# Loads of the first units one by one on two DMA queues, with weight splits and the activation add moved to other steps

## The chip, the cores and the metric

The kernel runs on one core of one Trainium2 chip. The metric is device time in microseconds (us) of one execution; the time given is the median of three runs. One further execution was profiled, and all rows come from it. Engines: TensorE (PE, with its weight loads PEld), VectorE (DVE), ScalarE (ACT), GpSimd (POOL), and SyncE (SP), which only issues DMAs here.

## The reference

Windowed attention over 2 x 576 tokens with 8 heads of 64 columns, then a feed-forward layer with softplus, then four dense experts weighted by gates.

```python
scores = q @ k.T / 8, kept where 0 <= i - j < 64, softmax over j      # per batch and head
x = attn @ v                                                          # 1152 x 512
h = x @ w_in                                                          # 512 -> 2048
g = np.maximum(h, 0.0) + np.log1p(np.exp(-np.abs(h)))
x = g @ w_out                                                         # 2048 -> 512
p = domain_probs / (domain_probs.sum(-1, keepdims=True) + 1e-09)
out = sum(p[:, e:e + 1] * (np.maximum(x @ w1[e], 0) @ w2[e]) for e in range(4))   # 512 -> 1024 -> 512
```

## The kernel before

**Units.** Attention is cut into 24 units. A unit is 192 query rows (three windows of 64) of one pair of heads. Two units make a group g, whose data lie in one slot: queries and keys of both (1280 columns, 640 for each unit) and then the values of both (768 columns). Groups 0 to 2 go into the slots of unit_in, 3 and 4 into a spare area (part), later groups into freed slots. For each unit u: scores(u) on TensorE (three matmuls of 128 x 128, float32, two records each in the trace); masked_scores(u) on VectorE (adds the mask, takes the maximum of each row, three pieces); softmax_exp(u) on ScalarE (three exponentials with row sums); row_inverse(u) on VectorE, for units 2 to 8 with the small addition add_eps(u) done by GpSimd; the normalising on VectorE up to unit 10, on GpSimd from unit 11; transpose_probs(u) on TensorE; copy_pT(u) on ScalarE; weigh_values(u) on TensorE; x_high(u) on ScalarE and x_low(u) on VectorE, which split the result into two float32r parts.

**The two-part products.** A matmul operand is a high part, rounded to float32r, and a low part, the difference. Each product is three matmuls (high x high, low x high, high x low). So every weight is split too: the high part by a copy on ScalarE or VectorE, the low part (wa_lo for the up weights, wb_lo for the down weights) by a subtraction on VectorE or GpSimd.

**The up and down steps.** After the first units, step k (0 to 47) has TensorE do up(k): hidden tile f = k mod 8 of a chunk of 384 tokens, 12 matmuls. In the same step it does the transposes of unit k + 8, the scores of unit k + 10, down_width(k - 3) (12 matmuls) and weigh_values(k + 8). Four pieces of up for tiles 0 and 1 (start_up) are put among the last units ahead of step 0. In the first chunk up(f) waits for wa_hi and wa_lo to reach f + 1. ScalarE's step k has the absolute value, exponential and logarithm of tile k. VectorE's step k has the maxima of unit k + 10, rounded, hidden_low of the tile before, relu_ln, the row inverse, x_low of unit k + 8, activation (the add that joins the parts; it waits for GpSimd's subtraction lost), and then the splits of weights that stand in its tables.

**The tables.** FIRST_SPLIT = {4: 0, 5: 1, 7: 2, 8: 3, 9: 4} gives, for a unit of the first ten, the tile of the first up weights whose high part VectorE casts behind the normalising of that unit (up_high). GpSimd makes the low parts of these tiles in halves (up_low_half), in its own program order between the small additions. LATE_SPLIT = {3: 5, 4: 6, 5: 7} gives for a step k the tile that ScalarE and VectorE split in that step. split_down(k - 2), for wb, follows it in each step from 3 on. From q = 0 on, after step 47, the experts run; the change doesn't touch them.

**Queues.** Every engine runs its instructions in program order. SyncE's order of loads is: unit 0 queries and keys, unit 1 the same, group 1 queries and keys, group 0 values, group 2, group 1 values, group 3, up weights pair 0, group 4, up pair 1, down pair 0, group 5 (waits until unit 1 is weighed), up pair 2 (waits for wa_hi and wa_lo to be 2), and so on. A pair is 512 KB and holds two tiles.

## Time and profile before

| | us |
|---|---|
| median of three runs | 631.67 (631.52 to 632.1) |
| the profiled execution | 631.56 |
| its span, first to last instruction | 629.8 |
| TensorE busy | 621.8 (99%) |
| VectorE / ScalarE / GpSimd busy | 388.0 / 276.7 / 88.9 |

The span is what the trace shows; the rest of the profiled execution's time lies around it. Times of rows count from the start of the span. A row of the timeline gives the start, the duration, the engine, the line, the operation, output and inputs, how many instructions are merged in it and, in brackets, how long the engine was idle before it and what ended that. Matmuls are pipelined, so their rows overlap.

### The profile page before, as it was taken

To read this page: it belongs to the slowest core of one execution; us is meant where nothing else is said; L and a number is where in the kernel's file an instruction comes from. 1 tells how busy PE (TensorE), PEld (TensorE's weight loads), DVE (VectorE), ACT (ScalarE), POOL (GpSimd) and SP (SyncE) were. 2 spreads that over 40 slices of the span, in tenths; PEclk is the share of its full clock that TensorE was granted. 3 is DMA by queue.
4 is the path that set the end of the run, shared out by engine and by line. 5 is a ranking of instruction groups with operands and counts; after the bars stand their busy time and mean duration, and the time that the engine had idled before them with its cause. 6 is when DMAs were issued, how large, how long until landed. Compare 5 with 4: busy or idle time off the path is not lost.

```text
span 629.8 us, 10144 instructions
## 1 busy us (share of the span) xinstructions
PE 621.8 (99%) x3892; PEld 579.0 (92%) x3892; DVE 388.0 (62%) x840; ACT 276.7 (44%) x635; POOL 88.9 (14%) x92
## 2 busy tenths in 40 slices
PE   8999999999999999999999999999999999999998
PEld 7789999999999999998998988988988988988987
DVE  5896674577646588887277277276276376376342
ACT  6986765566445455552342332332332432432410
POOL 2653333323333332000000000000000000000000
PEclk9999999999999999999999999999999999999999
DMA  8814130123100010022102103003003003000012
GB/s 330 348 68 193 69 135 1 35 100 138 64 2 0 1 35 34 1 68 101 35 0 101 34 1 104 31 1 110 25 1 122 12 2 131 4 0 1 1 51 100
DMA packets 10704, 40.78 MB, mean 65 GB/s; under 512 B 1312, under 2 KB 1568, under 8 KB 9376
## 3 DMA queue, kind: packets, MB, share of 16 engines
q1 hardware_dynamic: 10656, 40.13, 17.7%
q8 instruction: 31, 0.51, 0.4%
q14 instruction: 17, 0.14, 0.1%
HBM read 37.77 MB, written 2.36 MB: 64 GB/s over the span
## 4 chain that ended last, share of the span: by engine, by line
PE 94%; ACT 1%; DVE 1%; DMA 1%; issue 1%; SPq 0%; POOL 0%; DVEq 0%; ACTq 0%
PE banks L1123 31%; PE banks L1099 28%; PE banks L1068 16%; PE banks L1048 15%; PE banks L1035 1%; DMA unit_in<-in_units 1%; PE banks L1009 1%; PE banks L1022 1%; ACT prob L498 1%; PE banks L1115 0%; DVE sp_l L734 0%; DVE prob L684 0%; ACT hid_hi L539 0%; ACT probT L507 0%; ACT sp_l L534 0%
## 5 line engine op out<-in xcount | busy, mean ns | idle before, releaser
L1123 PE MATMUL banks<-wb_hi,ehid_hi 128*128 128x512 f32 x284 | 110.5, 389 | 0.0
L1123 PE MATMUL banks<-wb_lo,ehid_hi 128*128 128x512 f32 x284 | 110.5, 389 | 0.0
L1123 PE MATMUL banks<-wb_hi,ehid_lo 128*128 128x512 f32 x284 | 110.5, 389 | 0.0
L431 POOL TENSOR_TENSOR sp_c<-sp_e,sp_c 128x384 f32<-128x384 f32 x48 | 63.6, 1324 | 135.3 <-DVE sp_c L720 135.3
L862 DVE SCALAR_TENSOR_TENSOR part<-banks,gate,part 128x512 f32<-128x512 f32 x62 | 46.6, 751 | 54.0 <-PE banks L1123 54.0
L1099 PE MATMUL banks<-T_lo,aop_hi 128*128 128x288 f32 x256 | 75.6, 295 | 0.0
L1099 PE MATMUL banks<-T_hi,aop_lo 128*128 128x288 f32 x256 | 75.6, 295 | 0.0
L1099 PE MATMUL banks<-T_hi,aop_hi 128*128 128x288 f32 x256 | 75.3, 294 | 0.0
L1068 PE MATMUL banks<-hid_hi,wb_hi 128*128 128x384 f32 x192 | 65.8, 342 | 0.8 <-DVE wb_lo L672 0.7
L1048 PE MATMUL banks<-xy_hi,wa_hi 128*128 128x384 f32 x192 | 66.3, 345 | 0.0
L1068 PE MATMUL banks<-hid_hi,wb_lo 128*128 128x384 f32 x192 | 64.3, 335 | 0.0
L1068 PE MATMUL banks<-hid_lo,wb_hi 128*128 128x384 f32 x192 | 64.3, 335 | 0.0
L1048 PE MATMUL banks<-xy_hi,wa_lo 128*128 128x384 f32 x192 | 64.2, 335 | 0.0
L1048 PE MATMUL banks<-xy_lo,wa_hi 128*128 128x384 f32 x192 | 64.2, 334 | 0.0
L1123 PEld LDWEIGHTS banks<-wb_hi,ehid_lo 128*128 128x128 f32 x284 | 53.3, 188 | 11.1
L1123 PEld LDWEIGHTS banks<-wb_lo,ehid_hi 128*128 128x128 f32 x284 | 53.3, 188 | 10.8
L1123 PEld LDWEIGHTS banks<-wb_hi,ehid_hi 128*128 128x128 f32 x284 | 53.3, 188 | 10.8
L1099 PE MATMUL banks<-B_hi,aop_lo 128*128 128x288 f32 x192 | 56.7, 295 | 0.0
L1099 PE MATMUL banks<-B_lo,aop_hi 128*128 128x288 f32 x192 | 56.6, 295 | 0.0
L1099 PE MATMUL banks<-B_hi,aop_hi 128*128 128x288 f32 x192 | 56.4, 294 | 0.0
L522 ACT ACTIVATE sp_e<-banks 128x384 f32<-128x384 f32 x48 | 23.5, 489 | 75.0 <-PE banks L1048 75.0
L570 ACT ACTIVATE kept<-banks 128x576 f32<-128x576 f32 x16 | 10.4, 651 | 90.9 <-PE banks L1099 90.9
(106 smaller groups left out, 1247.5 us busy)
## 6 DMA issues: line engine op xcount, KB each, us to landing
unit_in<-in_units SPq DMA_DIRECT2D x8, 1024.0 KB, 6.3
raw_a<-in_w SPq DMA_DIRECT2D x16, 512.0 KB, 3.3
raw_b<-in_w SPq DMA_DIRECT2D x16, 512.0 KB, 3.3
raw_a<-in_w_in SPq DMA_DIRECT2D x8, 512.0 KB, 6.0
raw_b<-in_w_out SPq DMA_DIRECT2D x8, 512.0 KB, 4.2
part<-in_units SPq DMA_DIRECT2D x2, 1024.0 KB, 12.1
out_dram<-part SPq DMA_DIRECT2D x8, 256.0 KB, 2.0
unit_in<-in_units SPq DMA_DIRECT2D x2, 384.0 KB, 7.7
```

Source lines behind the costliest of these rows:

```text
L431: pool.tensor_tensor(sp_c[:, s, :], sp_e[:, s, :], sp_c[:, s, :], ALU.subtract).then_inc(lost_done, 1)
L498: e = act.activation(prob[:, u % 3, w, :], prob[:, u % 3, w, :], ACT.Exp, bias=negmax[:, u % 3, w:w + 1], scale=-1.0, accum_out=rowsum[:, ...
L522: act.activation(sp_e[:, s, :], up_bank(i - 1)[:, 0:CH], ACT.Abs).then_inc(abs_done, 1)
L570: act.activation(kept[i][:, :, :], Z[i], ACT.Copy).then_inc(p1_copied, 1)
L862: dve.scalar_tensor_tensor(out=acc[:, T, :], in0=TOKEN_BANKS[T], scalar=gate[:, T, e:e + 1], in1=acc[:, T, :], op0=ALU.mult, op1=ALU.add). ...
L1009: m = pe.matmul(score_bank(u)[:, P * w:P * w + P], q_slots[s][:, u % 2, w, :], k_slots[s][:, u % 2, WIN * w:WIN * w + P], start=True, stop ...
L1022: m = pe.transpose(pT_bank(u)[:, P * w:P * w + P], prob[:, u % 3, w, :], ident[:, :])
L1035: m = pe.matmul(o_bank(u)[D * h:D * h + D, WIN * w:WIN * w + WIN], v_slots[s][:, w, c:c + D], probT[:, u % 2, w, WIN * h:WIN * h + WIN], s ...
L1048: m = pe.matmul(bank[:, 0:CH], wa[a][:, f, k, :], xy[x][:, c, k, :], start=(k == 0 and i == 0), stop=(k == KT - 1 and i == 2))
L1068: m = pe.matmul(sums[t][:, 0:CH], wb[a][:, f, P * t:P * t + P], hid[x][:, f, :], start=(f == 0 and i == 0), stop=(f == FT - 1 and i == 2))
L1099: m = pe.matmul(into[:, s, :], aop[a][:, i, row, k, :], bop[name][b][:, k, HC * s:HC * s + HC], start=(fresh and k == 0 and j == 0), stop= ...
L1123: m = pe.matmul(TOKEN_BANKS[T], ehid[x][:, i, P * T:P * T + P], wb[a][:, f, :], start=(i == 0 and j == 0), stop=(i == 3 and j == 2))
```

## The change

- SyncE issues unit 0, unit 1 (queries and keys, 320 KB each), values of group 0, queries and keys of group 2, values of group 1, group 3, values of group 2, and then as before. ScalarE issues queries and keys of units 2 and 3, ahead of its table load. The scores of units 0 to 3 wait for a semaphore each.
- The three score matmuls of unit 0 go into three banks, and VectorE takes each as it comes (first_scores).
- FIRST_SPLIT moves tiles 0 and 1 from units 4 and 5 to units 5 and 6; GpSimd's order of halves follows, and its halves of wb wait until unit 10 is normalised.
- LATE_SPLIT becomes {2: 5, 5: 6, 6: 7}.
- VectorE's activation of steps 0 to 2 moves from the end of its step to behind the maxima of the next.

```diff
--- before.py
+++ after.py
@@ -32,7 +32,8 @@
 N_WARM = 8
 SLOTS = 3
 EARLY = 2
-SPLIT_GROUPS = 2
+SPLIT_GROUPS = 3
+SINGLE = 4
 Q_COLS = 2 * 3 * P
 K_COLS = 2 * (UNIT + WIN)
 UNIT_QK = 3 * P + UNIT + WIN
@@ -210,6 +211,10 @@
         def score_bank(u):
             return ps_score[u % 2 if u < ALT_SCORED else 0]
 
+        def score_block(u, w):
+            bank = (score_bank(0), ps[1], ps[2])[w] if u == 0 else score_bank(u)
+            return bank[:, P * w:P * w + P]
+
         def pT_bank(u):
             return ps[3] if u < ALT_UNITS and u % 2 else ps_pT
 
@@ -240,14 +245,15 @@
         raw_a_in = [sem(f"raw_a_in{j}") for j in range(2)]
         raw_b_in = [sem(f"raw_b_in{j}") for j in range(2)]
         unit_landed = [sem(f"unit_landed{i}") for i in range(SLOTS + EARLY)]
-        scores_landed = [sem(f"scores_landed{g}") for g in range(SPLIT_GROUPS)]
-        first_unit_landed = sem("first_unit_landed")
+        scores_landed = sem("scores_landed")
+        unit_scores_landed = [sem(f"unit_scores_landed{u}") for u in range(SINGLE)]
         gate_in = sem("gate_in")
         out_sent = sem("out_sent")
         warm_zero = sem("warm_zero")
         consts = sem("consts")
         score_done = sem("score_done")
         negmax_done = sem("negmax_done")
+        first_scores = sem("first_scores")
         first_maxima = sem("first_maxima")
         exp_done = sem("exp_done")
         eps_done = sem("eps_done")
@@ -291,9 +297,9 @@
 
 
 
-        FIRST_SPLIT = {4: 0, 5: 1, 7: 2, 8: 3, 9: 4}
+        FIRST_SPLIT = {5: 0, 6: 1, 7: 2, 8: 3, 9: 4}
         EPS_AHEAD = range(2, SCORED - 1)
-        LATE_SPLIT = {3: 5, 4: 6, 5: 7}
+        LATE_SPLIT = {2: 5, 5: 6, 6: 7}
 
         def f32(ap):
             return ap.bitcast(F32)
@@ -318,8 +324,12 @@
 
             QK = Q_COLS + K_COLS
 
+            def unit_queries_keys(u):
+                cols = slice(UNIT_QK * (u % 2), UNIT_QK * (u % 2) + UNIT_QK)
+                sp.dma_start(slots[u // 2][:, cols], units[u // 2][:, cols]).then_inc(unit_scores_landed[u], 16)
+
             def first_queries_keys(g):
-                sp.dma_start(slots[g][:, 0:QK], units[g][:, 0:QK]).then_inc(scores_landed[g], 16)
+                sp.dma_start(slots[g][:, 0:QK], units[g][:, 0:QK]).then_inc(scores_landed, 16)
 
             def first_values(g):
                 sp.dma_start(slots[g][:, QK:SLOT], units[g][:, QK:SLOT]).then_inc(unit_landed[g], 16)
@@ -345,13 +355,13 @@
             def down_in(b):
                 return lambda j: w_out[4 * b + j]
 
-            sp.dma_start(slots[0][:, 0:UNIT_QK], units[0][:, 0:UNIT_QK]).then_inc(first_unit_landed, 16)
-            sp.dma_start(slots[0][:, UNIT_QK:2 * UNIT_QK], units[0][:, UNIT_QK:2 * UNIT_QK]).then_inc(scores_landed[0], 16)
-            first_queries_keys(1)
+            unit_queries_keys(0)
+            unit_queries_keys(1)
             first_values(0)
-            attention_inputs(2)
+            first_queries_keys(2)
             first_values(1)
             attention_inputs(3)
+            first_values(2)
             up_weights(0, up_in(0), (0,))
             attention_inputs(4)
             up_weights(0, up_in(0), (1,))
@@ -447,25 +457,25 @@
                 pool.wait_ge(exp_done, u + 1)
                 pool.tensor_scalar(rowsum[:, u % 3, :], rowsum[:, u % 3, :], EPS, None, ALU.add).then_inc(eps_ahead, 1)
 
-            for u in (2, 3, 4):
+            for u in (2, 3, 4, 5):
                 add_eps(u)
-            for i, unit in enumerate((4, 5, 6, 7)):
-                add_eps(unit + 1)
-                if unit in FIRST_SPLIT:
+            for i, unit in enumerate((5, 6, 7, 8)):
+                if unit + 1 in EPS_AHEAD:
+                    add_eps(unit + 1)
+                if i < 2:
                     pool.wait_ge(wa_hi, FIRST_SPLIT[unit] + 1)
                 else:
                     pool.wait_ge(norm_done, unit + 1)
                 up_low_half(i // 2, i % 2)
-            for i, unit in zip(range(len(FIRST_SPLIT) - 1, 2 * len(FIRST_SPLIT) - 2), (8, 9, 9, 9)):
-                pool.wait_ge(norm_done, unit + 1)
-                if i == 4:
-                    pool.wait_ge(wa_hi, 3)
-                elif i == 6:
-                    pool.wait_ge(wa_hi, 4)
+            for i in range(4, 8):
+                pool.wait_ge(norm_done, SCORED)
+                if i % 2 == 0:
+                    pool.wait_ge(wa_hi, i // 2 + 1)
                 up_low_half(i // 2, i % 2)
             for k in range(STEPS):
                 lost(k // FT, k % FT)
                 if k == 0:
+                    pool.wait_ge(norm_done, SCORED + 1)
                     pool.wait_ge(wb_hi, 1)
                     down_low_half(0)
                     down_low_half(1)
@@ -478,6 +488,9 @@
         @block.scalar
         def _(act):
 
+            for u in (2, 3):
+                cols = slice(UNIT_QK * (u % 2), UNIT_QK * (u % 2) + UNIT_QK)
+                act.dma_start(slots[u // 2][:, cols], units[u // 2][:, cols]).then_inc(unit_scores_landed[u], 16)
             act.preload_act_table_set("natural_log_exp_and_others")
 
             def split_up(b, f):
@@ -674,14 +687,19 @@
 
             def masked_scores(u):
 
-                dve.wait_ge(score_done, u + 1)
+                if u > 0:
+                    dve.wait_ge(score_done, u + 1)
                 if u >= 3:
                     dve.wait_ge(pT_done, u - 2)
                 c, half, _ = unit_place(u)
                 first = (2 * c + half) % 3 == 0
                 for w in range(3):
                     m = 0 if first and w == 0 else 1
-                    e = dve.tensor_tensor_reduce(prob[:, u % 3, w, :], score_bank(u)[:, P * w:P * w + P],
+                    if u == 0 and w < 2:
+                        dve.wait_ge(first_scores, w + 1)
+                    elif u == 0:
+                        dve.wait_ge(score_done, 1)
+                    e = dve.tensor_tensor_reduce(prob[:, u % 3, w, :], score_block(u, w),
                                                  mask[:, m, :], -SCALE, BIG, ALU.add, ALU.min,
                                                  negmax[:, u % 3, w:w + 1])
                     if u == 0 and w < 2:
@@ -892,6 +910,8 @@
                 n, f = k // FT, k % FT
                 if k + SCORED < N_UNITS:
                     masked_scores(k + SCORED)
+                if 0 < k <= LAG:
+                    activation((k - 1) // FT, (k - 1) % FT)
                 if k < LAG:
                     rounded(n, f)
                     relu_ln(n, f)
@@ -909,7 +929,8 @@
                         row_inverse(k + SCORED)
                     if k + WEIGHED < N_UNITS:
                         x_low(k + WEIGHED)
-                activation(n, f)
+                if k >= LAG:
+                    activation(n, f)
                 if n >= 1 and f == LAG - 1:
                     for t in range(KT):
                         first_out(n - 1, t)
@@ -997,17 +1018,19 @@
         def _(pe):
             def scores(u):
                 s = slot_of(u // 2)
-                if u == 0:
-                    pe.wait_ge(first_unit_landed, 16)
+                if u < SINGLE:
+                    pe.wait_ge(unit_scores_landed[u], 16)
                 elif u < 2 * SPLIT_GROUPS:
-                    pe.wait_ge(scores_landed[u // 2], 16)
+                    pe.wait_ge(scores_landed, 16)
                 else:
                     pe.wait_ge(unit_landed[s], arrived(u // 2))
                 if u >= 2:
                     pe.wait_ge(negmax_done, last_of_score_bank(u))
                 for w in range(3):
-                    m = pe.matmul(score_bank(u)[:, P * w:P * w + P], q_slots[s][:, u % 2, w, :],
+                    m = pe.matmul(score_block(u, w), q_slots[s][:, u % 2, w, :],
                                   k_slots[s][:, u % 2, WIN * w:WIN * w + P], start=True, stop=True)
+                    if u == 0 and w < 2:
+                        m.then_inc(first_scores, 1)
                 m.then_inc(score_done, 1)
 
             def transpose_probs(u):
```

VectorE's program, at the ends of steps 5 and 6. In it, sp_l<-sp_l,sp_c is the activation add of the step, wa_lo a late split, wb_lo the split of a down weight. Before:

```order
177 L712 TENSOR_TENSOR xy_lo<-banks,xy_hi 128x192 [waits x_hi]
178 L734 TENSOR_TENSOR sp_l<-sp_l,sp_c 128x384 [waits bank_read,lost_done]
179 L667 TENSOR_TENSOR wa_lo<-raw_a,wa_hi 128x512 [waits wa_hi,wa_lo]
180 L672 TENSOR_TENSOR wb_lo<-raw_b,wb_hi 128x512 [waits wb_hi]
...
192 L712 TENSOR_TENSOR xy_lo<-banks,xy_hi 128x192 [waits x_hi]
193 L734 TENSOR_TENSOR sp_l<-sp_l,sp_c 128x384 [waits bank_read,lost_done]
194 L672 TENSOR_TENSOR wb_lo<-raw_b,wb_hi 128x512 [waits wb_hi]
```

The same two places in the changed kernel:

```order
176 L730 TENSOR_TENSOR xy_lo<-banks,xy_hi 128x192 [waits x_hi]
177 L752 TENSOR_TENSOR sp_l<-sp_l,sp_c 128x384 [waits bank_read,lost_done]
178 L680 TENSOR_TENSOR wa_lo<-raw_a,wa_hi 128x512 [waits wa_hi,wa_lo]
179 L685 TENSOR_TENSOR wb_lo<-raw_b,wb_hi 128x512 [waits wb_hi]
...
191 L730 TENSOR_TENSOR xy_lo<-banks,xy_hi 128x192 [waits x_hi]
192 L752 TENSOR_TENSOR sp_l<-sp_l,sp_c 128x384 [waits bank_read,lost_done]
193 L680 TENSOR_TENSOR wa_lo<-raw_a,wa_hi 128x512 [waits wa_hi,wa_lo]
194 L685 TENSOR_TENSOR wb_lo<-raw_b,wb_hi 128x512 [waits wb_hi]
```

Before, the wa_lo row of step 5 is tile 7, the last of the first block, and step 6 has none; now step 5 has tile 6 and step 6 has tile 7, and the splits of the steps 3 and 4 are gone (tile 5 stands in step 2).

GpSimd's program behind the sums of the first units, before; wa_lo rows are halves of tiles, rowsum rows the small additions, the last row is half of wb_lo:

```order
16 L448 TENSOR_SCALAR rowsum<-rowsum 128x3 [waits exp_done] x3
17 L435 TENSOR_TENSOR wa_lo<-raw_a,wa_hi 128x256 [waits wa_hi]
18 L448 TENSOR_SCALAR rowsum<-rowsum 128x3 [waits exp_done]
19 L435 TENSOR_TENSOR wa_lo<-raw_a,wa_hi 128x256 [waits wa_hi]
20 L448 TENSOR_SCALAR rowsum<-rowsum 128x3 [waits exp_done]
21 L435 TENSOR_TENSOR wa_lo<-raw_a,wa_hi 128x256 [waits norm_done]
...
29 L442 TENSOR_TENSOR wb_lo<-raw_b,wb_hi 128x256 [waits wb_hi]
```

And in the changed kernel:

```order
16 L458 TENSOR_SCALAR rowsum<-rowsum 128x3 [waits exp_done] x4
17 L445 TENSOR_TENSOR wa_lo<-raw_a,wa_hi 128x256 [waits wa_hi]
18 L458 TENSOR_SCALAR rowsum<-rowsum 128x3 [waits exp_done]
19 L445 TENSOR_TENSOR wa_lo<-raw_a,wa_hi 128x256 [waits wa_hi]
20 L458 TENSOR_SCALAR rowsum<-rowsum 128x3 [waits exp_done]
21 L445 TENSOR_TENSOR wa_lo<-raw_a,wa_hi 128x256 [waits norm_done] x2
...
27 L452 TENSOR_TENSOR wb_lo<-raw_b,wb_hi 128x256 [waits wb_hi,norm_done]
```

One more unit's addition stands ahead of every half: the second half of tile 0 (row 19) came behind the addition for unit 6 and now comes behind that for unit 7.

## Rows read from the trace of the kernel before

**Rows 1.** Busy time by stretch: stretch, length, each engine's busy time (instructions), clock, DMA.

```profile
15.00:20.00 5.00, 4.61 (x60) 3.82 (x59) 4.82 (x25) 4.90 (x22) 1.91 (x4) 1.00 1.02 411
...
20.00:50.00 30.00, 27.72 (x234) 25.57 (x235) 26.00 (x94) 24.85 (x83) 18.07 (x21) 1.00 0.52 200
50.00:629.00 579.00, 577.05 (x3500) 538.54 (x3498) 349.25 (x676) 237.56 (x494) 65.47 (x52) 1.00 0.14 48
```

**Rows 2.** Timeline, end of step 5: unit 13's value product to VectorE's splits.

```profile
53.80 0.57 PE L1035 MATMUL banks<-probT,unit_in 128*64 128x64 f32 x12
54.30 0.45 PE L1048 MATMUL banks<-xy_hi,wa_hi 128*128 128x384 f32 x1
...
54.41 0.33 ACT L514 ACTIVATE xy_hi<-banks 128x192 fp32r<-128x192 f32 x1 [0.36 <-PE banks L1035]
...
54.78 0.36 DVE L712 TENSOR_TENSOR xy_lo<-banks,xy_hi 128x192 fp32r<-128x192 f32 x1 [0.31 <-ACT xy_hi L514]
55.05 0.73 DVE L734 TENSOR_TENSOR sp_l<-sp_l,sp_c 128x384 f32<-128x384 f32 x1
55.71 0.68 DVE L667 TENSOR_TENSOR wa_lo<-raw_a,wa_hi 128x512 fp32r<-128x512 f32 x1
```

**Rows 3.** Timeline, end of step 6: the first matmul of up(7), VectorE's last two.

```profile
60.19 0.45 PE L1048 MATMUL banks<-xy_hi,wa_hi 128*128 128x384 f32 x1
...
60.95 0.74 DVE L734 TENSOR_TENSOR sp_l<-sp_l,sp_c 128x384 f32<-128x384 f32 x1
61.61 0.68 DVE L672 TENSOR_TENSOR wb_lo<-raw_b,wb_hi 128x512 fp32r<-128x512 f32 x1
```

**Rows 4.** Timeline, SyncE: issue of unit 1 and of units 2 and 3.

```profile
1.16 0.42 SPq L349 DMA_DIRECT2D unit_in<-in_units  x1
...
1.63 0.42 SPq L322 DMA_DIRECT2D unit_in<-in_units  x1
```

**Rows 5.** DMA issues of the first 7.6 us: size each, median us to landing.

```profile
unit_in<-in_units SPq DMA_DIRECT2D x2, 320.0 KB, 3.9
unit_in<-in_units SPq DMA_DIRECT2D x1, 640.0 KB, 6.0
```

**Rows 6.** Timeline: scores 0 and 1, first exponential of unit 2, scores 4.

```profile
4.61 1.73 PE L1009 MATMUL banks<-unit_in 128*128 128x128 f32 x12
...
9.52 0.39 ACT L498 ACTIVATE prob<-prob,negmax 128x128 f32<-128x128 f32 x1
...
11.08 0.94 PE L1009 MATMUL banks<-unit_in 128*128 128x128 f32 x6 [0.27 <-DMA unit_in<-in_units]
```

**Rows 7.** Timeline, 20 to 46 us: the relay between the engines.

```profile
20.21 0.42 PE L1048 MATMUL banks<-xy_hi,wa_hi 128*128 128x384 f32 x1
...
20.61 0.73 POOL L435 TENSOR_TENSOR wa_lo<-raw_a,wa_hi 128x256 fp32r<-128x256 f32 x1
...
22.01 0.28 DVE L684 CUSTOM_DVE_ANT_0 prob<-banks,mask 128x128 f32<-128x128 f32 x1
...
23.35 0.33 SPq L333 DMA_DIRECT2D raw_a<-in_w_in  x1
...
23.76 0.85 POOL L435 TENSOR_TENSOR wa_lo<-raw_a,wa_hi 128x256 fp32r<-128x256 f32 x1 [0.49 <-DVE prob L705]
...
26.77 0.80 DVE L870 CAST wa_hi<-raw_a 128x512 fp32r<-128x512 f32 x1 [0.98 <-DMA raw_a<-in_w_in]
...
29.52 1.42 POOL L442 TENSOR_TENSOR wb_lo<-raw_b,wb_hi 128x256 fp32r<-128x256 f32 x2
29.54 0.74 DVE L694 TENSOR_SCALAR rowsum<-rowsum 128x3 f32<-128x3 f32 x1 [0.34 <-ACT prob L498]
...
31.41 0.55 PE L1022 MATMUL banks<-ident,prob 128*128 128x128 f32 x3 [0.86 <-DVE prob L705]
...
45.65 0.41 PE L1068 MATMUL banks<-hid_hi,wb_hi 128*128 128x384 f32 x1 [0.71 <-DVE wb_lo L672]
```

**Rows 8.** One line's instructions to 60 us: shortest, median and longest in ns.

```profile
L694 DVE TENSOR_SCALAR rowsum<-rowsum x10: 160/170/736, 7.5 to 60.0; 128x3 f32<-128x3 f32 x10
```

## The prediction

> **What bounds the kernel now.** I read the busy time by stretch first. From 50 us on TensorE works 577.05 of 579.00 us, and between 20 and 50 us 27.72 of 30 [rows 1]. So the kernel has two regimes. Up to about 46 us TensorE is fed by a relay of ScalarE, VectorE, GpSimd and the loads, and only the moment at which it becomes full counts. After that every microsecond that TensorE waits is lost for good, and every moved instruction that hands it an operand has to be held against the place where TensorE asks for it. In the timeline the change of regime is the first matmul of the down step of tile 1, at 45.65 us, which waited 0.71 us for VectorE's wb_lo [rows 7]. The profiled run took 631.56 us against a span of 629.8 us; the median of the runs is 631.67. I add what the span gains or loses to 631.67.
>
> **Part 1, the late splits, decides the sum.** The low half of weight tile f of the first block (wa_lo, f 0 to 7) must be there when up(f) starts on TensorE, since up waits for wa_lo >= f + 1 in the first chunk. VectorE's step k works on the output of up(k), so it runs behind TensorE, and a split that ends step k can only serve up(k + 1) or later. LATE_SPLIT was {3: 5, 4: 6, 5: 7}: every tile was split two steps before its use. It becomes {2: 5, 5: 6, 6: 7}: tile 5 is split three steps ahead, but tile 6 only in step 5 and tile 7 only in step 6, one step before their use. The trace tells whether one step is enough. Step 5 of VectorE: TensorE weighs the values of unit 13 from 53.80 to 54.37, ScalarE copies the result (x_high) at 54.41, VectorE's x_low follows at 54.78, the activation add at 55.05, and then the split of a weight tile at 55.71, for 0.68 us, to 56.39 [rows 2]. That split is tile 7 today and tile 6 in the changed kernel. But TensorE starts up(6) at 54.30 [rows 2]. It will find wa_lo at 6 and wait 56.39 + 0.03 - 54.30 = 2.12 us. VectorE can't be earlier: the add stands behind x_low in its order, and x_low hangs on the same value product of TensorE that directly precedes up(6). So the wait is counted from TensorE's own clock and no lead of VectorE shortens it. Step 6 has the same form: the add at 60.95 and after it the next split at 61.61 [rows 3]. There stands today the split of wb; in the changed kernel the split of tile 7 comes first, and takes 0.68 us [rows 2] to 62.29. TensorE wants up(7) at 60.19 [rows 3]. The wait is 62.29 + 0.03 - 60.19 = 2.13 us, and the wait before it doesn't pay it, since all of step 6 hangs on TensorE's products of that step. Together 4.25 us, both behind 45.65 us, where nothing gives them back. What is queued behind the waiting up: the next transposes, scores, down step and value product, so everything. The split of tile 5 in step 2 lies long before up(5) and costs VectorE 0.68 us there that it saves in step 3; that is in part 3.
>
> **Part 2, the loads and the first units.** Queries and keys of unit 0 were issued first, those of unit 1 at 1.16 us (320 KB each, 3.9 us to landing in the middle: 5.1 us), those of units 2 and 3 together at 1.63 us (640 KB, 6.0 us: 7.6 us) [rows 4, 5]. Now ScalarE issues units 2 and 3 at the same time as SyncE issues 0 and 1, on a second queue. The bytes of all four were 1280 KB by 7.6 us before. If the queues don't slow each other, unit 1 stays at 5.1 us; if they share evenly, it lands with the last of the four, 7.6 us. I take 6.8 us, nearer the second, since all four are issued within one microsecond. The Trainium skill speaks against this change: "DMA: Bandwidth & Descriptors", section "Queues, rings and completion order", has each DMA engine go round robin between the queues it has work for, and another section of that page says that issuing from a second engine saves issue time alone. No row of this trace has two busy queues. By that rule unit 1 would land at about 7.6 us and the sum would be 0.8 us higher.
>
> The price of a late unit 1: VectorE's maxima of unit 1 stand ahead of the normalising of unit 0, so all hangs on it. Today scores 0 and 1 end at 4.61 + 1.73 = 6.34 and the exponentials of unit 2 start at 9.52, 3.2 us later, with about 0.3 us of slack in between [rows 6]. With unit 1 at 6.8 us its scores (0.9 us) end at 7.7 and the exponentials of unit 2 start at 7.7 + 2.9 = 10.6, which is 1.1 us late. The load of unit 4 (group 2) today stops TensorE for 0.27 us at 11.08 [rows 6]; its queries and keys now go without its values and ahead, so this wait goes, and 0.8 us of lateness remains. The new one-by-one start of unit 0 (three banks, a count per window) helps nothing then, because unit 1 is late behind it. ScalarE is busy 4.90 us of the 5 from 15 to 20 us [rows 1], so it carries the lateness on unchanged to unit 7. The two DMA issues on ScalarE lie ahead of its table load, in time where it has nothing else: 0.
>
> **Part 3, the relay from 20 to 46 us.** The splits of tiles 0 and 1 move one unit later on VectorE, and their low halves on GpSimd with them. The second half of tile 0 now takes the slot that a half has at 20.61 (0.73 us), behind the sum of unit 7. TensorE asks for it at 20.21 [rows 7]. So this wait is new: 20.61 + 0.73 = 21.34, plus 0.8 of lateness, is 22.14 in place of 20.21. Behind it stand scores 9, whose maxima start 1.47 us later in a chain without slack, at 23.6 in place of 22.01, 1.6 late [rows 7]. The last half of tile 1 then takes the slot behind the normalising of unit 8 (23.76 for 0.85 us today), and ends at 26.2. SyncE's load of the next weights waits for it: issued at 26.3 in place of 23.35, so the cast that waited for this load at 26.77 comes at 29.7, 2.9 late [rows 7]. Now the gains. GpSimd's half of wb ran at 29.52 while VectorE's tiny add at 29.54 took 0.74 us, and an operation of that kind takes 0.17 [rows 7, 8]; the normalising behind it was held up too, by less, so I put both at 0.8 us, and the new wait for normalised unit 10 keeps GpSimd away. The Trainium skill, "GPSIMD Engine Reference", section "Specifications", has VectorE and GpSimd share their memory interfaces; the trace agrees, with the 0.74 us. So the transposes of unit 10, today at 31.41, or 4.64 us after the cast, come 3.8 us after 29.7, at 33.5: 2.1 late. From there TensorE needed 14.24 us to 45.65, of which 0.71 was the wait for wb_lo [rows 7]. The activation add is moved behind the next maxima, so that ScalarE gets these sooner and VectorE waits less for GpSimd, and tile 5 leaves step 3. Bounds: 14.24 us if nothing is gained, 13.53 if that wait goes, and somewhat less if smaller waits go with it. I take 13.4: 46.9, which is 1.25 late. With unit 1 at 5.1 us the same chain gives about 0.4 us early, with unit 1 at 7.6 us about 2.0 late. I take 1.1.
>
> **Sum:** 4.25 + 1.1 = 5.35 us, 631.67 + 5.35 = 637.0.
>
> **Rivals.** (a) The second queue doesn't slow units 0 and 1. For it: the transfers are small and SyncE's come first; against it: nothing in the trace shows that the DMA engines give one queue precedence. Then 631.67 + 4.25 - 0.4 = 635.5. (b) Not slower: the split of tile 6 ends before up(6) is asked for, so part 1 falls away. It decides at 54.30 us: a split done by then costs nothing. It would need VectorE's step 5 to be 2.1 us ahead of where its own x_low allows, so only a wrong reading of the step numbers makes it true. Then the time is 631.67 - 0.4 to + 1.1, taken as 631.5. (c) The relay gains more than I think: the front end comes 1.5 us early and only part of one wait remains, 633. (d) The waits cost more than they last, because 2.1 us is over twice the wait at 31.41 (0.86) [rows 7], and the granted clock, 1.00 or 2.4 GHz in these stretches [rows 1], may fall; that would give 638 to 640.
>
> **Chances.** Forecast 0.55, (a) 0.28, (b) 0.05, (c) 0.04, (d) 0.08. The range takes in the forecast with its bounds (5.35 - 1.0 and + 0.8), (a) down to 634.5, and the lower part of (d): 634.5 to 638.5. A measurement of this kernel tells 0.2% (1.3 us) from no change: faster 0.03, same 0.05, slower 0.92.
>
> **What would show it.** In the profile of the changed kernel TensorE's first up matmul of tiles 6 and 7 each shows about 2.1 us of idle time before it, released by VectorE's subtraction into wa_lo, in the stretch from 54 to 66 us, and nowhere between 70 us and the end anything new. The landing of unit 1 shows as the start of the fourth score matmul: 5.2 us would be (a), 6.8 to 7.6 the forecast. TensorE's idle time at the first up matmul near 21 to 22 us, released by GpSimd, shows part 3, and the first down matmul of tile 1 lies between 45.2 and 47.7 us. The prediction is wrong if the two waits are under 1.5 us each, or if that down matmul is over 1.5 us from 46.8.

## The result and the profile after

| | median us (range) | mean granted clock |
|---|---|---|
| before | 631.57 (631.37 to 632.1) | 1.000 |
| changed | 643.12 (640.08 to 643.73) | 1.000 in the profiled execution, 0.989 to 0.997 in the five others |

The ratio is 1.0172, with a 95% interval of 1.015 to 1.0194: 11.6 us slower, where 5.3 were forecast. The changed kernel's executions differ with their clock: 640.08 at 1.000, 641.13 at 0.997, 643.0 and 643.25 at 0.994, 643.67 and 643.73 at 0.989. The profile is of the first, with a span of 638.3 us against 629.8. So two things need an explanation: the 8.5 us between the spans, and the 3.0 us between the profiled execution and the median.

The late end of the profile first. These rows of TensorE and VectorE answer to [rows 2, 3]:

```profile
59.91 0.68 DVE L680 TENSOR_TENSOR wa_lo<-raw_a,wa_hi 128x512 fp32r<-128x512 f32 x1
60.69 0.41 PE L1071 MATMUL banks<-xy_hi,wa_hi 128*128 128x384 f32 x1 [2.12 <-issue]
67.99 0.68 DVE L680 TENSOR_TENSOR wa_lo<-raw_a,wa_hi 128x512 fp32r<-128x512 f32 x1
68.77 0.41 PE L1071 MATMUL banks<-xy_hi,wa_hi 128*128 128x384 f32 x1 [2.13 <-issue]
```

TensorE's first matmul of up(6) and of up(7) follows VectorE's split into wa_lo. The waits are 2.12 and 2.13 us, as forecast. "issue" in the brackets names no releaser, so the split is recognised by its place: it ends at 60.59, and the matmul starts 0.1 us later. From 120 to 629 us TensorE works 508.95 of 509.00 us, so nothing is added or given back there:

```profile
120.00:629.00 509.00, 508.95 (x2998) 475.10 (x2998) 307.56 (x536) 197.66 (x369) 44.76 (x33) 1.00 0.13 43
```

The early end, answering to [rows 4 to 7], by the timeline of all engines. The last row is the change of regime, the first down matmul of tile 1:

```profile
0.71 0.89 ACTq L493 DMA_DIRECT2D unit_in<-in_units  x2
0.72 0.86 SPq L329 DMA_DIRECT2D unit_in<-in_units  x2
...
5.94 1.65 PE L1030 MATMUL banks<-unit_in 128*128 128x128 f32 x6 [1.12 <-DMA unit_in<-in_units]
...
12.79 0.39 ACT L511 ACTIVATE prob<-prob,negmax 128x128 f32<-128x128 f32 x1
...
24.05 0.41 PE L1071 MATMUL banks<-xy_hi,wa_hi 128*128 128x384 f32 x1 [0.83 <-issue]
...
25.52 0.29 DVE L702 CUSTOM_DVE_ANT_0 prob<-banks,mask 128x128 f32<-128x128 f32 x1 [0.66 <-PE banks L1030]
...
28.20 0.33 SPq L343 DMA_DIRECT2D raw_a<-in_w_in  x1
...
31.57 0.52 DVE L888 CAST wa_hi<-raw_a 128x512 fp32r<-128x512 f32 x1 [1.96 <-DMA raw_a<-in_w_in]
...
35.08 0.55 PE L1045 MATMUL banks<-ident,prob 128*128 128x128 f32 x3
...
48.15 0.52 PE L1045 MATMUL banks<-ident,prob 128*128 128x128 f32 x3 [1.06 <-DVE xy_lo L730]
...
49.83 0.41 PE L1091 MATMUL banks<-hid_hi,wb_hi 128*128 128x384 f32 x1 [0.49 <-DVE wb_lo L685]
```

| place | before | forecast | after | later by |
|---|---|---|---|---|
| exponentials of unit 2 start | 9.52 | 10.6 | 12.79 | 3.27 |
| maxima of unit 9 | 22.01 | 23.6 | 25.52 | 3.51 |
| SyncE issues the next up weights | 23.35 | 26.3 | 28.20 | 4.85 |
| VectorE's cast of them | 26.77 | 29.7 | 31.57 | 4.80 |
| transposes of unit 10 | 31.41 | 33.5 | 35.08 | 3.67 |
| first down matmul of tile 1 | 45.65 | 46.9 | 49.83 | 4.18 |

4.18 and 4.25 make 8.43 of the 8.5 us between the spans. The forecast had 1.1 in place of 4.18. Unit 0 itself started at 5.94 in place of 4.61, and unit 1 like this:

```profile
8.05 1.22 PE L1030 MATMUL banks<-unit_in 128*128 128x128 f32 x4 [0.46 <-DMA unit_in<-in_units]
```

### The profile page after: what moved, and what is told of

It reads as the page before. It is cut to its first block, busy times and chain, and to the rows that moved or that the text cites. A ratio compares the mean times of both kernels' runs of the same rounds, so it can differ in the third digit from the quotient of the medians.

```text
span 638.3 us, 10147 instructions
## 1 busy us (share of the span) xinstructions
PE 624.6 (98%) x3892; PEld 581.1 (91%) x3892; DVE 388.0 (61%) x840; ACT 276.4 (43%) x635; POOL 88.3 (14%) x92
## 4 chain that ended last, share of the span: by engine, by line
PE 92%; DVE 3%; issue 2%; ACT 1%; DMA 1%; POOL 0%; SPq 0%; DVEq 0%; ACTq 0%; POOLq 0%
PE banks L1146 30%; PE banks L1122 28%; PE banks L1091 16%; PE banks L1071 15%; PE banks L1030 1%; DMA unit_in<-in_units 1%; PE banks L1058 1%; DVE prob L702 1%; PE banks L1045 1%; ACT prob L511 1%; PE banks L1138 0%; DVE hid_lo L757 0%; DVE sp_l L752 0%; DVE xy_lo L730 0%; POOL wa_lo L445 0%
```

## The experiments

A name with a_ is the changed kernel with something undone or added, with b_ the kernel before with something added. In a_late_back, a_warm and the c_ kernels tiles 6 and 7 are split in the steps that they had before, and only tile 5 stays in step 2. The c_ kernels also have one queue of loads, and the d_ kernels have tile 5 back in step 3 too. In the table, "above" is the median minus that of the kernel before in the same session, and the last column is the start of the first down matmul of tile 1 in the profiled execution.

| kernel | median | above | ratio, 95% | tile 1 down |
|---|---|---|---|---|
| changed | 643.12 | 11.55 | 1.015 to 1.0194 | 49.83 |
| b_late | 638.6 | 6.6 | 1.0086 to 1.013 | 46.49 |
| b_late_short | 636.65 | 4.6 | 1.0064 to 1.0097 | 46.55 |
| b_late_fill | 636.48 | 4.9 | 1.005 to 1.0091 | 46.59 |
| a_late_back | 635.13 | 3.1 | 1.004 to 1.007 | 49.27 |
| a_one_queue | 639.21 | 7.2 | 1.0099 to 1.0141 | 46.83 |
| a_warm | 635.48 | 3.1 | 1.0028 to 1.0064 | 48.77 |
| a_fill | 639.46 | 7.9 | 1.0104 to 1.0135 | 49.28 |
| b_act_queue | 633.97 | 2.0 | 1.002 to 1.0046 | 48.07 |
| c_base | 633.45 | 1.0 | 1.0009 to 1.003 | 46.95 |
| c_act_undone | 633.21 | 0.8 | 1.0007 to 1.0027 | 48.98 |
| c_first_undone | 632.32 | -0.1 | 0.9987 to 1.0005 | 46.45 |
| d_late3 | 631.33 | -0.7 | 0.9986 to 1.0011 | 45.02 |
| d_late3_act | 631.8 | -0.2 | 0.9991 to 1.0011 | 46.06 |
| d_loads_only | 632.07 | 0.0 | 0.9991 to 1.0008 | 45.90 |

### The late splits alone, and undone

b_late, on the kernel before:

```diff
-        LATE_SPLIT = {3: 5, 4: 6, 5: 7}
+        LATE_SPLIT = {2: 5, 5: 6, 6: 7}
```

> The kernel before with only LATE_SPLIT changed to {2: 5, 5: 6, 6: 7}. Theory 'wait of up': the two waits ahead of up(6) and up(7) are 2.12 and 2.13 us here too and the start is as before, so about 631.6 + 4.3 = 635.9 us, with at most 0.3 us either way from tile 5's split in step 2. Rival 'the waits lower the clock': the same two waits, but the time of most executions is 2 to 4 us above the span that the waits explain, 638 to 640 us, with a mean granted clock below 1.

a_late_back, on the changed kernel:

```diff
-        LATE_SPLIT = {2: 5, 5: 6, 6: 7}
+        LATE_SPLIT = {2: 5, 4: 6, 5: 7}
```

> The changed kernel with LATE_SPLIT {2: 5, 4: 6, 5: 7}, so that tiles 6 and 7 are split in the steps they had before. Theory 'wait of up': both waits of 2.1 us vanish, the late front end (the first down matmul of tile 1 at 49.8 in place of 45.65 us) stays: 635.8 us in the undisturbed case. Rival 'front end lowers the clock': the scatter of 2 to 4 us over 640 seen in the changed kernel stays as well, 636 to 640 us. Rival 'the waits lower the clock': no scatter.

b_late has the two waits: up(6) and up(7) start like this.

```profile
57.36 0.66 PE L1048 MATMUL banks<-xy_hi,wa_hi 128*128 128x384 f32 x1 [2.12 <-issue]
...
66.85 0.41 PE L1048 MATMUL banks<-xy_hi,wa_hi 128*128 128x384 f32 x1 [2.12 <-issue]
```

But 2 x 2.12 is 4.24 us, and the median is 6.6 above. The spans of the two profiles, 637.9 against 629.8 us, differ by 8.1. Of this 0.84 lies ahead of tile 1's down matmul (46.49 against 45.65), where TensorE waited for the load of a later unit:

```profile
19.46 0.94 PE L1009 MATMUL banks<-part 128*128 128x128 f32 x6 [0.88 <-DMA part<-in_units]
```

The profile before has no wait there. The edit isn't the cause, since it changes nothing ahead of step 2, and b_late_short, the same up to step 5, has no such wait. That run is as late at tile 1 (46.55) by another load, with a wait of 1.58 us at 8.55 where before has 1.30 at 7.64. So it is scatter of the loads' landing between executions. What is left is 8.1 - 0.84 - 4.24 = 3.0 us behind the waits. The table of windows of b_late (busy time of PE, PEld, DVE, ACT, POOL, then the granted clock, DMA share, GB/s) shows where it went:

```profile
56.00:60.00 4.00, 2.64 (x8) 2.67 (x9) 1.86 (x4) 0.65 (x2) 0.24 (x1) 0.63 0.27 79
60.00:64.00 4.00, 4.00 (x26) 3.87 (x25) 1.85 (x9) 2.85 (x10) 0.77 (x1) 0.94 0.79 318
64.00:68.00 4.00, 1.88 (x19) 1.61 (x18) 2.64 (x7) 1.78 (x6) 1.31 (x2) 0.91 0.01 2
68.00:72.00 4.00, 4.00 (x21) 3.90 (x20) 0.23 (x3) 1.33 (x4) 0.00 (x0) 0.66 0.00 0
```

Behind each wait the granted clock falls for a part of the stretch, and its two levels are 1.2 and 2.4 GHz. The matmuls tell the same: from 57.82 to 60.38 us they start every 0.32 us,

```profile
57.82 0.52 PE L1048 MATMUL banks<-xy_lo,wa_hi 128*128 128x384 f32 x1
58.14 0.52 PE L1048 MATMUL banks<-xy_hi,wa_lo 128*128 128x384 f32 x1
```

where at 2.4 GHz the start to start is 0.17 us, as it is again from 60.61 on. Behind the second wait three matmuls start at the faster pace before the slower one sets in at 67.55. In the profiled execution of the changed kernel the clock stays at 1.00 behind both waits, which there cost only their length:

```profile
60.00:64.00 4.00, 3.31 (x22) 3.31 (x23) 1.19 (x2) 0.93 (x3) 0.00 (x0) 1.00 0.39 135
...
68.00:72.00 4.00, 3.23 (x22) 3.23 (x23) 1.27 (x3) 0.90 (x4) 0.00 (x0) 1.00 0.00 0
```

The pace bears this out, with 0.17 us from start to start right behind the first wait:

```profile
60.94 0.34 PE L1071 MATMUL banks<-xy_lo,wa_hi 128*128 128x384 f32 x1
61.11 0.34 PE L1071 MATMUL banks<-xy_hi,wa_lo 128*128 128x384 f32 x1
```

a_late_back has no wait behind 49.27, and its four executions all have a clock of 1.000.

### A shorter wait, and no idle time at all

b_late_short puts the splits of steps 5 and 6 ahead of the activation's addition:

```diff
+                if k in (5, 6):
+                    dve.wait_ge(wa_lo, LATE_SPLIT[k])
+                    split_up(0, LATE_SPLIT[k])
                 activation(n, f)
...
-                if k in LATE_SPLIT:
+                if k == 2:
```

> As b_late (before with the late splits alone: waits 2.12 and 2.12 us, first matmuls after them at a granted clock of 0.66 to 0.94 of full speed for some 12 us, 638.6), but in steps 5 and 6 the split stands ahead of the activation's addition, so that TensorE waits about 1.46 us twice in place of 2.12. If the clock falls after these waits as well, 2.9 + 2.4 above before: 637. If it holds, the waits alone count: 2.9 above before, 634.5 or less. If the waits are hidden, as no theory here has it, the time of before.

The waits came out at 1.79 us each, not 1.46, because VectorE now waits 0.23 us for ScalarE's high part of the tile first:

```profile
56.29 0.69 DVE L667 TENSOR_TENSOR wa_lo<-raw_a,wa_hi 128x512 fp32r<-128x512 f32 x1 [0.23 <-ACT wa_hi L485]
...
57.09 0.41 PE L1051 MATMUL banks<-xy_hi,wa_hi 128*128 128x384 f32 x1 [1.79 <-ACT wa_hi L485]
...
66.38 0.41 PE L1051 MATMUL banks<-xy_hi,wa_hi 128*128 128x384 f32 x1 [1.79 <-ACT wa_hi L485]
```

The time is 4.6 above, of which the waits are 3.58. The clock fell after 1.79 us as well: 0.70 in 56 to 60, 0.59 in 68 to 72 in the profiled execution, and a mean under 1.000 in three of four. But only the profiled execution paid much for it, with 639.26 us. The three others took 636.39 to 636.77, one of them at 1.000, so the median of four says little of what the clock costs after the shorter waits.

b_late_fill and a_fill keep the late splits and their delay, but TensorE works during it. The 12 matmuls go into the bank of the coming product, which overwrites it:

```diff
+                if s in (6, 7):
+                    pe.wait_ge(bank_read, before_in_bank(s))
+                    for _ in range(12):
+                        pe.matmul(up_bank(s)[:, 0:CH], wa[0][:, s - 1, 0, :], xy[0][:, 0, 0, :], start=True, stop=True)
```

> b_late (before with the late splits alone, 638.6) with 12 extra matmuls of 384 columns ahead of each of the two first matmuls that wait, into the same bank, which the real product overwrites: TensorE works for 12 x 0.164 = 1.97 us of each 2.12 us that it waited. If the time above the waits (638.6 - 632.0 - 4.25 = 2.4 us) is the granted clock falling because TensorE stood idle, the clock stays at 1.00 in every execution and the time is 635.9 to 636.3. If the late split costs in another way than by the idle time of TensorE (a queue behind VectorE, a bank), the time stays at 638.6 with the clock at 1.00. If the filler runs past the wait, at most 0.2 us more each.

> The changed kernel (643.12; in five of six executions a mean granted clock of 0.989 to 0.997) with the same filler. If the clock was what put most executions above the profiled one (640.08 at a clock of 1.000), all of them lie now at about 640 with a clock of 0.998 or more. If the three microseconds have another source, the median stays at 643.

In b_late_fill the filler stands in the wait's place, the granted clock is 1.00 in every one of the stretches, and the up matmuls behind it start 0.17 us apart at once:

```profile
55.24 2.36 PE L1166 MATMUL banks<-xy_hi,wa_hi 128*128 128x384 f32 x12
57.44 0.41 PE L1048 MATMUL banks<-xy_hi,wa_hi 128*128 128x384 f32 x1
...
57.86 0.33 PE L1048 MATMUL banks<-xy_hi,wa_lo 128*128 128x384 f32 x1
58.03 0.33 PE L1048 MATMUL banks<-xy_hi,wa_hi 128*128 128x384 f32 x1
```

```profile
56.00:60.00 4.00, 4.00 (x26) 3.84 (x25) 1.93 (x4) 0.93 (x3) 0.32 (x1) 1.00 0.23 70
...
68.00:72.00 4.00, 4.00 (x35) 3.68 (x34) 2.41 (x12) 3.64 (x13) 1.62 (x2) 1.00 0.00 0
```

All four executions of b_late_fill have a clock of 1.000, and the time above before falls from 6.6 to 4.9 us. Its profile leaves nothing over: the span is 5.2 us above before's (635.0 against 629.8), tile 1's down matmul is 0.94 us late, and the two delays make 4.25. The changed kernel falls from 11.6 to 7.9 us, and its four executions lie within 639.43 to 639.57, all below its fastest without the filler. The filler adds work and shortens nothing that is waited for. So the 3 us of most executions are shown to be idle time's effect on the clock; the other 0.6 of the 3.6 us are the front, 49.28 at tile 1's down matmul against 49.83. In a_fill the mean clock is still 0.997 in three of four; in the profile that is the front, with 0.86 in 5 to 10 us and 0.80 in 10 to 15 us. The execution at 1.000 took 639.47 and was no faster.

The Trainium skill, "TensorE: Matmul & The Clock Gate", section "The HAM clock gate (the "warmup" mystery)", has the array fall to 1.2 GHz when TensorE has been idle and return to 2.4 GHz after sustained work, and says that the warm-up at the start varies from run to run of one kernel. The traces agree with both levels, and here the fall in mid-kernel varies too: pace 0.32 and 0.17 us, and one kernel with 1.000 in one execution and 0.989 in another.

### The second queue

a_one_queue lets SyncE issue units 2 and 3, right behind 0 and 1:

```diff
-            for u in (2, 3):
-                cols = slice(UNIT_QK * (u % 2), UNIT_QK * (u % 2) + UNIT_QK)
-                act.dma_start(slots[u // 2][:, cols], units[u // 2][:, cols]).then_inc(unit_scores_landed[u], 16)
...
             unit_queries_keys(1)
+            unit_queries_keys(2)
+            unit_queries_keys(3)
```

> The changed kernel with queries and keys of units 2 and 3 issued by SyncE behind those of units 0 and 1, nothing on ScalarE's queue. Theory 'shared queues': unit 0's scores start near 4.6 us and unit 1's follow at once, scores run at 0.14 us a record, the front end is 3 us earlier, about 640.1 - 3.5 = 636.5 us with both waits of up left. Rival 'the relay is what costs': the start is earlier but the first down matmul of tile 1 stays within 1 us of 49.8, 639 to 640 us.

b_act_queue is the kernel before with one edit, the load of queries and keys of group 1 (640 KB) from ScalarE's queue in place of SyncE's:

```diff
-            first_queries_keys(1)
...
+            act.dma_start(slots[1][:, 0:Q_COLS + K_COLS], units[1][:, 0:Q_COLS + K_COLS]).then_inc(scores_landed[1], 16)
             act.preload_act_table_set("natural_log_exp_and_others")
```

> The kernel before with queries and keys of group 1 (640 KB) issued on ScalarE's queue instead of third on SyncE's, nothing else. Theory 'shared queues': units 0 and 1 (SyncE) share the DMA engines with it, unit 0 lands near 5.5 to 5.9 in place of 4.4 us and unit 1 near 7.5 to 8; 1.5 to 3 us slower, 633 to 634.5 us. Rival 'a second queue is free': landing of units 0 and 1 unchanged, 631.6 us.

On one queue unit 0's scores start at 4.61, as before, and unit 1's follow without a wait. Moving one transfer to ScalarE's queue in the kernel before makes unit 0 wait until 6.95:

```profile
4.61 1.78 PE L1029 MATMUL banks<-unit_in 128*128 128x128 f32 x12
```

```profile
6.95 3.92 PE L1009 MATMUL banks<-unit_in 128*128 128x128 f32 x18 [2.34 <-DMA unit_in<-in_units]
```

The DMA tables (KB of each, median us from issue to landing) of a_one_queue, of b_act_queue, and of the changed kernel:

```profile
unit_in<-in_units SPq DMA_DIRECT2D x4, 320.0 KB, 4.5
```

```profile
unit_in<-in_units ACTq DMA_DIRECT2D x1, 640.0 KB, 6.4
unit_in<-in_units SPq DMA_DIRECT2D x2, 320.0 KB, 6.5
```

```profile
unit_in<-in_units ACTq DMA_DIRECT2D x2, 320.0 KB, 6.4
unit_in<-in_units SPq DMA_DIRECT2D x2, 320.0 KB, 6.0
```

The first transfers have no precedence: with 640 KB in the other queue they took 6.5 us where they took 3.9 [rows 5]. The second queue costs 4.3 us in the changed kernel (11.6 against 7.2), 2.1 with the late splits out (3.1 against 1.0), and 2.0 alone. At tile 1's down matmul it is 3.0 us in the changed kernel (49.83 against 46.83); the other 1.3 us lie behind that, where these runs don't part the clock from scatter (a mean of 0.994 to 0.997 in a_one_queue, 0.989 to 1.000 with two queues). The Trainium skill, "DMA: Bandwidth & Descriptors", section "Queues, rings and completion order", has each DMA engine go round robin between queues. The runs agree in direction: neither queue was served first. By that rule unit 1 should have landed at about 7.6 us; it came at 8.0, and the measurement decides.

### Is it the clock in the front, too?

In the changed kernel the scores of units 1 and 2 ran at 0.24 us a record (2.93 us for 12), and those of unit 0 no faster (1.65 us for 6), which is the pace of the lower level, though the column of the granted clock reads 1.00 in 5 to 10 us. a_warm is a_late_back with more work before the first landing:

```diff
-N_WARM = 8
+N_WARM = 12
```

> The changed kernel with LATE_SPLIT {2: 5, 4: 6, 5: 7} (as a_late_back) and 12 warm-up matmuls in place of 8, so that TensorE works until about 5.9 us, when unit 0 lands on the shared queues. Theory 'clock': scores of units 0 to 2 then run at 0.14 us a record (the level of 2.4 GHz) in place of 0.24, unit 1's scores end 0.7 us earlier and the front end gains 0.7 us against a_late_back, 634.4 us. Rival 'landing alone': units 0 and 1 land at 5.9 and 8.0 us anyway and nothing changes, 635.1.

The pace of unit 0's scores went up to 0.14 us a record, and the exponentials of unit 2 moved from 12.25 in a_late_back to 11.74. Still unit 1 waited for its DMA:

```profile
5.84 0.83 PE L1030 MATMUL banks<-unit_in 128*128 128x128 f32 x6
...
8.07 1.60 PE L1030 MATMUL banks<-unit_in 128*128 128x128 f32 x12 [1.40 <-DMA unit_in<-in_units]
```

Tile 1's down matmul came 0.5 us earlier (48.77 against 49.27), and the median is no lower than a_late_back's. So the landing makes most of the front's loss, the pace at most 0.5 us. Why the column reads 1.00 while the pace is halved stays open.

### What is left: halves, addition, tile 5, loads

c_base is the changed kernel on one queue, with LATE_SPLIT {2: 5, 4: 6, 5: 7}.

> The changed kernel with all four loads on SyncE's queue and LATE_SPLIT {2: 5, 4: 6, 5: 7}: what is left is the one-by-one loads, first_scores, FIRST_SPLIT and GpSimd's order, and the moved activation add. The two causes add up in theory: the first down matmul of tile 1 at 46.8 us as in the run with one queue (45.65 before) and no wait of up behind it, 631.6 + 1.2 = 632.8 us. Rival 'the causes overlap': 631.6 us or less.

c_act_undone puts the activation's addition back at the end of its step:

```diff
-                if 0 < k <= LAG:
-                    activation((k - 1) // FT, (k - 1) % FT)
...
-                if k >= LAG:
-                    activation(n, f)
+                activation(n, f)
```

> As c_base, with the activation add of steps 0 to 2 back at the end of its step. Theory 'the moved add costs': GpSimd's subtraction is late, the add ahead of the late split and of x_low delays transposes of unit 12 (idle 1.05 us ahead of them); undone, these come earlier and the first down matmul of tile 1 lies 1 us earlier than in c_base, 631.8 us. My prediction had it the other way: undoing it would cost about 0.8 us, 633.6.

c_first_undone is c_base with the splits of tiles 0 and 1, and GpSimd's halves of them, at their old units:

```diff
-        FIRST_SPLIT = {5: 0, 6: 1, 7: 2, 8: 3, 9: 4}
+        FIRST_SPLIT = {4: 0, 5: 1, 7: 2, 8: 3, 9: 4}
```

> As c_base, with FIRST_SPLIT {4: 0, 5: 1, ...} and GpSimd's order of halves as before (its halves of wb still wait for unit 10). Theory 'the halves one unit later cost': the wait of 0.76 us at the first up matmul for wa_lo vanishes, SyncE's third load of up weights is issued 1.5 us or more earlier, the cast that waits for it too; the first down matmul of tile 1 comes 1 to 1.5 us earlier, 631.5 us. Rival: the wait moves to VectorE's cast of tile 0 behind unit 4 (the load lands at 15.8 us), within 0.3 us of c_base.

The profiled execution of c_act_undone waited 2.31 us for the load of a later unit at 19.77, so its 48.98 in the table says nothing of the edit; the medians do. c_base is 1.0 us above before, c_act_undone 0.8, c_first_undone -0.1. So the halves one unit later cost 1.1 us in the medians (0.5 at tile 1's down matmul, 46.95 against 46.45), and the rest of the change in the front costs nothing in sum. The sum has parts of both signs, as the d_ runs show. c_base has TensorE wait for GpSimd's half and SyncE issue the next load behind it; in c_first_undone the wait is gone, and the same load goes out 0.93 us earlier. The rows of c_base, and then of c_first_undone:

```profile
25.41 0.33 SPq L343 DMA_DIRECT2D raw_a<-in_w_in  x1
25.47 0.41 PE L1070 MATMUL banks<-xy_hi,wa_hi 128*128 128x384 f32 x1 [0.76 <-POOL wa_lo L447]
```

```profile
24.48 0.33 SPq L343 DMA_DIRECT2D raw_a<-in_w_in  x1
...
44.76 0.52 PE L1045 MATMUL banks<-ident,prob 128*128 128x128 f32 x3 [1.09 <-DVE xy_lo L730]
```

The last row is a wait that the forecast did not have: TensorE waits 1.09 us at the transposes of unit 12, for VectorE's x_low. It stands in the changed kernel too (1.06 us at 48.15). The d_ runs ask whether the split of tile 5 in step 2 makes it. d_late3 is c_first_undone with the split in step 3:

```diff
-        LATE_SPLIT = {2: 5, 4: 6, 5: 7}
+        LATE_SPLIT = {3: 5, 4: 6, 5: 7}
```

> As the run without the later halves (one queue, GpSimd's three later halves of the first weight block in their old places, span 630.5), but the split of tile 5 goes back from step 2 to step 3. In that run TensorE waited 1.09 us for the low part of unit 12 ahead of its transposes. If the split put into step 2 makes that wait, it goes, the first down matmul of tile 1 comes at about 45.4 in place of 46.45, and the time is about 631.3. If the wait comes from the later load of the next weight block, it stays and so does the time, 632.3.

d_late3_act is d_late3 with the addition back, as in c_act_undone.

> As d_late3 with the activation's addition back at the end of its step: the kernel before with the loads one by one on one queue, the scores of units 0 and 1 taken apart, and the low halves of the second weights waiting for unit 10. If the moved addition gives nothing, as its undoing alone showed (633.21 against 633.45), the time is that of d_late3, 631 to 632; if it gives the 0.3 to 0.5 us for which TensorE waits at the down matmul of tile 1, 0.3 to 0.5 more.

d_loads_only is d_late3_act without the new wait of GpSimd:

```diff
-                    pool.wait_ge(norm_done, SCORED + 1)
```

> The kernel before with the loads of units 0 to 3 one by one on one queue and the scores of units 0 and 1 taken apart, and nothing else. If only what follows the loads loses the time, this is not slower than before and may be up to 0.5 us faster (631.1 to 631.6). If the loads themselves cost, since queries and keys of units 2 and 3 land later than in one transfer of 640 KB, it is slower by the 0.3 to 1 us by which the exponential of unit 2 is later (632 to 632.6).

In d_late3 the wait at the transposes of unit 12 is gone, and the next one, for wb_lo, is 1.09 us:

```profile
42.75 0.51 PE L1045 MATMUL banks<-ident,prob 128*128 128x128 f32 x3
...
45.02 0.41 PE L1091 MATMUL banks<-hid_hi,wb_hi 128*128 128x384 f32 x1 [1.09 <-DVE wb_lo L685]
```

From the cast of the late load to that matmul it takes 45.02 - 26.92 = 18.10 us, against 46.45 - 27.83 = 18.62 with tile 5 in step 2. So that split costs 0.5 us at this place: moving it back removes a wait of 1.09 us, of which 0.6 comes back as the wait for wb_lo (1.09 in place of 0.49). The medians, each against before in its session, differ by 0.6 us in the same direction, but executions of d_late3 spread from 630.64 to 634.65. The split in step 2 doesn't make the wait alone. In b_late it stands there too, and the transposes of unit 12 start without a wait that the trace shows; from the transposes of unit 10 to tile 1's down matmul it takes 46.49 - 32.32 = 14.17 us, against 14.24 before. b_late lacks the held-back halves of wb and the moved addition, and with the addition back the wait stays, at 0.88 us (c_act_undone). It takes tile 5 in step 2 and, most likely, the held-back halves with it; no run has these two alone. d_late3_act has 46.06 - 27.11 = 18.95, so the moved addition is worth 0.85 us in the trace, with tile 5 in step 3. With tile 5 in step 2 it is 0.3 (48.98 - 30.38 = 18.60 in c_act_undone, 46.95 - 28.62 = 18.33 in c_base). The medians show 0.5 for it in d_late3 (631.8 against 631.33) and the other sign in c_base (633.21 against 633.45), and no interval separates them.

d_late3_act and d_loads_only differ by one line, GpSimd's wait for unit 10, so this pair prices the gain that the forecast put at 0.8 us. First d_late3_act, then d_loads_only:

```profile
31.02 0.55 PE L1042 MATMUL banks<-ident,prob 128*128 128x128 f32 x3
...
46.06 0.41 PE L1088 MATMUL banks<-hid_hi,wb_hi 128*128 128x384 f32 x1 [1.09 <-DVE wb_lo L685]
```

```profile
31.66 0.55 PE L1041 MATMUL banks<-ident,prob 128*128 128x128 f32 x3 [0.86 <-DVE prob L722]
...
45.90 0.41 PE L1087 MATMUL banks<-hid_hi,wb_hi 128*128 128x384 f32 x1 [0.71 <-DVE wb_lo L684]
```

Counted from the cast of the late load (27.11 and 26.91), the transposes of unit 10 come 3.91 us after it in place of 4.75. Tile 1's down matmul comes 18.95 after it in place of 18.99. The 0.8 us are gained at the transposes and given back by tile 1, through a wait of 0.40 us at the transposes of unit 12 and a longer one for wb_lo (1.09 for 0.71). The medians, 631.8 and 632.07, aren't separated.

The loads one by one, with unit 0's scores taken apart, neither gain nor cost: 632.07 against 632.02. No kernel here is measurably better than before; d_late3 has the lowest median, but its interval takes in 1.

## Why the prediction was wrong

The direction and the main mechanism were right, the size was not: 637.0 with a range to 638.5, and 643.12 measured. Two steps failed. The sum priced the two waits of 2.1 us at their length and put the clock at nothing, and the clock cost 3.0 us. And it put the late front at 1.1 us, where 4.18 were measured. Either would have carried the time over the range by itself.

- **Part 1, the late splits: right as delay.** 2.12 and 2.13 us forecast, 2.12 and 2.13 measured, and 2.12 twice in b_late. Counting the wait from TensorE's own product of that step held although the rows had moved by 4.2 us. Both lost for good, as said.
- **Rival (d), the granted clock: given 0.08, and it was what happened**, on top of the forecast and not in its place. It was priced at 1 to 3 us; the filler took away 1.7 us in b_late and 3.6 us in the changed kernel, 3.0 of them the clock. The first step that failed is the one that took the length of the wait as its whole price. The 0.86 us at [rows 7] with a clock of 1.00 was the only evidence, and it said nothing about 2.1.
- **Part 2, the landing of unit 1: the bound was too narrow.** I took 6.8 us between 5.1 and 7.6, and it came at 8.0. The upper end assumed that two queues together carry the four transfers as fast as one did. Two more things were left out: that unit 0 is late as well (5.94 for 4.61), and that the scores behind it ran at half pace. The exponentials of unit 2 were 3.27 us late instead of 1.1. Rival (a), the second queue without harm, held 0.28 and was the wrong one to fear.
- **Part 3, the relay: the chain was right, one increment wrong.** TensorE's wait for the last half (0.83 us), maxima, load issue and cast lie 1.9 us behind the forecast each, which is the front's lateness (2.2 more than forecast at unit 2) passed on nearly unchanged. The gain from GpSimd staying away was real at the transposes of unit 10: VectorE's small addition took 0.17 us in place of 0.74 [rows 8], and from the cast to the transposes of unit 10 it took 3.51 us (forecast 3.8, before 4.64). But from there to tile 1's down matmul it took 14.75 us and not 13.4. I had carried the gain through to that matmul, let the wait for wb_lo go and tile 5's move and the addition help. The pair of d_late3_act and d_loads_only shows that the gain doesn't last to tile 1. In the changed kernel 0.49 us of the wait for wb_lo remain, and tile 5 in step 2, most likely together with the held-back halves, makes a wait of 1.06 us at the transposes of unit 12.

The difference adds up. At the down matmul: 1.87 us from the cast, -0.29 from the cast to the transposes, 1.35 from there, together 2.93. 0.15 us had been rounded off in choosing 1.1, and the clock adds 643.12 - 640.08 = 3.04. Together 6.12 us, and 637.0 + 6.12 = 643.12.

The row named ahead as decisive, the down matmul more than 1.5 us from 46.8, did show the prediction wrong (49.83). The start of the fourth score matmul, 8.0, lay above both values named.

## What to carry to other kernels

- A new wait of TensorE in a stretch where it is otherwise always busy can cost more than its length; two of 2.1 us did here in most executions. Price it with the matmuls behind it at half pace, and look at the mean clock of all executions, since one profile may show none of it.
- Moving a load to a second queue delayed the loads that stood ahead of it in the first (6.5 us for 3.9). Where the first transfers start the chain, keep them alone in front.
- Before an operation moves later, ask which step's own product it hangs on. A split that can end only after the engine's next request costs the same wait whatever lead the engine has.
- Follow a gain in a relay to the place where the engine becomes full. 0.8 us at one product were gone 15 us later, in waits for what had been held back.

## What was not expected of the hardware

- The clock fell after idle times of 1.79 and 2.12 us that lay 8 to 9.5 us apart, and did not in one execution of six of the changed kernel, with the same two waits, nor in one of four of b_late_short. Filler matmuls in the idle time kept it at 1.00 in all four executions of b_late_fill.
- 320 KB issued first took 3.9 us to land with one queue at work and 6.0 to 6.5 us with two.
